# The order in which the four sums of weights are loaded in the second block

## What was changed

For each pair SyncE issued the loads of the next pair's sums in the order 1, 2 and, after some loads of attention, 3, 0. Now it issues 0, 1 and, after the same loads, 2, 3. The waits of each load, its data and its slot are the same; the code is common to all four blocks, and loads of attention stand between the halves only in the second block.

```diff
                     if more:
+                        load_sum(q + 1, 0)
                         load_sum(q + 1, 1)
-                        load_sum(q + 1, 2)
                     if blk == SEVEN[0] and p == 2:
                         load_rest(first + 1)
                     if blk == SEVEN[0] and p == 3:
                         load_kT(first + 2)
                     if more:
+                        load_sum(q + 1, 2)
                         load_sum(q + 1, 3)
-                        load_sum(q + 1, 0)
```

## The computation

```python
x = attn_out.transpose(0, 2, 1, 3).reshape(B * S, H * D)   # 3072 tokens x 512
h = x @ w_in                                               # 512 x 2048
g = where(h >= 1, h, where(h <= -1, 0, (h + 1) ** 2 / 4))
x2 = g @ w_out                                             # 2048 x 512
...
# second layer: x2 @ w2_in (512 x 1024), softmax-weighted, normalised, @ w2_out
```

## Baseline

| what | value |
|---|---|
| time, median of 3 runs | 842.45 us (842.28 to 844.89) |
| profiled execution: time, span | 841.4 us, 839.6 us |
| TensorE matmuls busy | 832.1 us, 99% |
| VectorE, ScalarE, GpSimd busy | 65%, 42%, 35% |
| granted TensorE clock | 1.0 of full speed |
| loads of a sum (`s<-w_sums`) | 128 of 256 KB, 3.2 us median from issue to landing |

### Profiler output for the unedited kernel

The page is one execution under the profiler, slowest core; times in us unless marked ns, Lnnn a source line. Parts: engine busy times, 40 slices in busy tenths (PEclk is TensorE's granted clock), DMA queues, the critical chain, the costliest instruction groups (busy, mean ns, idle before and its releaser), DMA issues.

```text
span 839.6 us, 15184 instructions
## 1 busy us (share of the span) xinstructions
PE 832.1 (99%) x5876; PEld 711.1 (85%) x5876; DVE 545.0 (65%) x1020; ACT 355.6 (42%) x557; POOL 294.9 (35%) x278
## 2 busy tenths in 40 slices
PE   9999999999999999999999999999999999999998
PEld 7788888888898889888888988888888888888886
DVE  5655666675755486455855453667889888898831
ACT  2444442332422143222423133355567767666632
POOL 2777655454223343235222122237431123211000
PEclk9999999999999999999999999999999999999999
DMA  9933447864444534444444304210175544555351
GB/s 341 385 133 133 142 160 253 273 238 154 152 139 136 166 114 148 143 151 139 139 151 121 123 11 151 101 49 3 54 233 170 183 139 151 166 182 169 123 182 57
DMA packets 75592, 129.21 MB, mean 154 GB/s; under 512 B 7552, under 2 KB 25984, under 8 KB 75520
## 3 DMA queue, kind: packets, MB, share of 16 engines
q1 hardware_dynamic: 74944, 127.71, 46.7%
q10 hardware_dynamic: 576, 0.52, 0.2%
HBM read 94.65 MB, written 33.55 MB: 153 GB/s over the span
## 4 chain that ended last, share of the span: by engine, by line
PE 98%; DMA 1%; SPq 0%; issue 0%; ACT 0%; DVE 0%
PE acc L726 32%; PE h L615 19%; PE o_ps L1586 16%; PE p L1478 14%; PE h L696 10%; PE att L558 2%; DMA s<-w_sums 1%; PE att L572 1%; PE att L590 1%; PE h L546 1%; PE acc L747 1%; PE att L582 1%; PE att L546 1%; PE acc L558 0%; PE h L713 0%; PE att L538 0%
## 5 line engine op out<-in xcount | busy, mean ns | idle before, releaser
L726 PE MATMUL acc<-g_hi,w 128*128 128x512 f32 x768 | 257.3, 396 | 0.0
L726 PEld LDWEIGHTS acc<-g_hi,w 128*128 128x128 f32 x768 | 144.2, 188 | 32.4 <-issue 1.2
L726 PE MATMUL acc<-g_lo,w 128*128 128x512 f32 x384 | 149.9, 390 | 0.0
L1076 DVE TENSOR_TENSOR h<-h 128x256 f32<-128x256 f32 x192 | 79.9, 423 | 104.0 <-ACT h L770 51.1
L1244 POOL TENSOR_TENSOR g_lo<-g_raw,g_hi 128x512 fp32r<-128x512 f32 x48 | 65.0, 1353 | 138.9 <-ACT g_hi L770 138.7
L840 ACT ACTIVATE g_raw<-g_raw,half_bias 128x512 f32<-128x512 f32 x48 | 34.8, 726 | 179.7 <-DVE g_raw L1063 179.7
L1244 POOL TENSOR_TENSOR g_lo<-gate_odd,g_hi 128x512 fp32r<-128x512 f32 x48 | 64.4, 1342 | 123.4 <-ACT g_hi L770 123.3
L615 PE MATMUL h<-x_hi,s 128*128 128x256 f32 x512 | 93.0, 281 | 3.1 <-DMA s<-w_sums 3.1
L615 PEld LDWEIGHTS h<-x_hi,s 128*128 128x128 f32 x512 | 79.9, 189 | 5.1 <-DMA s<-w_sums 3.5
L726 PEld LDWEIGHTS acc<-g_lo,w 128*128 128x128 f32 x384 | 72.2, 188 | 12.8
L696 PE MATMUL h<-x_hi,w 128*128 128x512 f32 x248 | 81.6, 390 | 0.0
(11 more groups left out here) (152 smaller groups left out, 1645.6 us busy)
## 6 DMA issues: line engine op xcount, KB each, us to landing
s<-w_sums SPq DMA_DIRECT2D x128, 256.0 KB, 3.2
z<-zq SPq DMA_DIRECT2D x24, 512.0 KB, 2.8
zt<-z SPq DMA_DIRECT2D x92, 128.0 KB, 3.0
kT<-in_kT SPq DMA_DIRECT2D x24, 256.0 KB, 3.8
q<-in_q SPq DMA_DIRECT2D x24, 256.0 KB, 3.8
v<-in_v SPq DMA_DIRECT2D x24, 256.0 KB, 3.2
w_sums<-s_made SPq DMA_DIRECT2D x6, 1024.0 KB, 4.6
x2T<-y SPq DMA_DIRECT2D x24, 256.0 KB, 2.8
```

The lines of the kernel that those rows point to most:

```text
L726: last = mm(acc[m][:, :], ww, gg[:, f % 2, :], start=f == 0 and t == 0, stop=f == FT1 - 1 and t == 2)
L1076: tt(out, of_product(p), other, ALU.add).then_inc(sem["taken1"], 1)
```

## Expected

The prediction took TensorE to bound the whole kernel, busy 832.1 of 839.6 us. Removing its two stops, 1.47 and 1.66 us, gave 842.45 - 3.1 = 839.3 us, range 838.0 to 841.8.

## On the chip

The kernel now needs 0.61% less time.

The kernel takes 838.05 us after the change (837.80 to 838.31, six executions) and 843.04 us before it (841.99 to 844.89, six). The ratio is 0.9939 with a 95% interval of 0.9926 to 0.9951: faster by 0.6%, 5.0 us between the medians. The executions also lie closer together: 0.5 us from lowest to highest after, 2.9 us before.

The account below looks back on a forecast made before the run.

Parts of the forecast that it names:

- What bounds, and what is removed: Second block: TensorE, busy 832.1 of 839.6 us, stops for sum 0 at product 7 of pairs 2 and 3; both stops go.
- Nothing given back: Around pairs 2 and 3: nothing is added, sums 2 and 3 should land in time, and little should be given back.
- the feared stops: Some pairs: sums 2 and 3 land late behind attention loads, two or three 1.5 us stops, 843.5 us; slower given 0.04.
- VectorE and GpSimd were said to wait for TensorE: At the stops in the second block: both engines wait for TensorE, so little of the 3.1 us should be given back.
- The size of a stop: Ahead of product 7 in the second block: 1.47 us for pair 2 and 1.66 us for pair 3, 3.13 us together.
- the gain is thus both stops, 3.1 us: Pairs 2 and 3, second block: removing both waits for sum 0 gains their idle time, 842.45 - 3.1 = 839.3 us.

## Afterwards

### Why the prediction named the right mechanism and too small a gain

The prediction was a gain of 3.1 us, 842.45 to 839.3 us; measured were 5.0 us, 843.04 to 838.05 us.

**What bounds, and what is removed: right.** It said that TensorE sets the end and that in the second block it stops twice for data, 1.47 and 1.66 us, both times for sum 0 of a pair (pairs 2 and 3, counted from 0), which was issued last of the four. After the change the trace has no stop for a sum, TensorE's 836.2 us span is all but full, and the new order in those two pairs alone took the kernel from 843.12 to 838.68 us, 4.4 of the 5.0 us, while the new order in all other pairs left it at 842.79 us. The main cause of the gain is that sum 0 of these two pairs is now on hand when product 7, which reads it, comes. For pair 2 it is issued as the first of four loads instead of the fourth. For pair 3 it is issued at 139.50 instead of 148.24 us, no longer behind the load of sum 2, which waited for its slot until 145.83. That wait the prediction had left out; it spoke only of the loads of attention ahead of sum 0.

**Nothing given back: right.** Sums 2 and 3, now the late ones, landed in time in every pair of the execution traced; the feared stops for them did not appear, and no other engine made TensorE wait between 105 and 510 us. One reason given for it was read loosely: VectorE and GpSimd were said to wait for TensorE, but GpSimd's long waits before (31.8 us between 105 and 175) were for ScalarE.

**The size of a stop: wrong.** The step that failed is "the gain is thus both stops, 3.1 us". The term was taken from the idle time in one trace of one execution, and nothing was added for what a stop costs besides; the measured gain is 5.0 us (4.1 to 6.2 by the interval). The runs showed parts that the term left out:

- The slower start. The 12 matmuls behind a stop took 1.70 us instead of 1.43, so two stops cost 0.5 us on top; 3.13 + 0.54 is the 3.7 us by which the trace after is faster in this stretch.
- The clock. In 21 of 39 executions of the kernel before the mean granted clock was 0.998 or less of full speed, and these took 844.13 us in the median; the other 18 took 842.12 us. 2.0 us in about half of the executions is about 1.1 us on average, an estimate. With both stops removed none of 10 executions was at the lower clock (four with the new order in the two pairs, six with the full change). Of the two stops that of pair 3 seems to matter more: left alone it came with the lower clock in 5 of 9 executions, that of pair 2 left alone in none of 5; but these are few, and the stop of pair 2 lengthened to 2.8 us came with it in 3 of 10. The profiled execution of before had kept its clock, so its trace could not show this, and where the others lost theirs no trace shows. An execution with a stop lengthened to 2.8 us did show a loss: half speed behind the stop, 1.5 us. So in a kernel that TensorE fills, not only its waits and its work move the end, but its clock too.
- A longer stop in other executions, and a third one. The stops at these two places were between 1.2 and 2.1 us in the traces taken; and product 7 of pair 1 waited 0.2 and 0.6 us in two of the four traces where its sums kept the old order. With the new order in pairs 2 and 3 alone the stop cost 0.45 us in the trace, most of the 0.6 us by which that kernel falls short of the full change; a kernel with the new order in pairs 1, 2 and 3 and no other was not timed.

4.1 us between the executions of before that kept the clock and the kernel after (842.12 to 838.05), and 1.1 us of clock, make 5.2 us, near the 5.0 measured. The pairs fit too. With pair 2's stop removed alone the kernel gained 1.9 us, against 1.47 + 0.27 = 1.7 us; with pair 3's removed alone it gained 3.1 us, against 1.66 + 0.27 = 1.9 us and the 1.1 us of clock. The share of the clock alone is an average over executions, not a row of a trace, and it is argued, not shown: an execution at the lower clock may have had a longer stop as well.

**The range**, 838.0 to 841.8 us from 842.45 before, followed from the term: a gain of 0.7 to 4.5 us, with more room below 3.1 us than above, since a late load could appear elsewhere. The 5.0 us lie beyond it. That the 838.05 us themselves lie just inside is luck, as the kernel before came out at 843.04 us this time. There was a hint against so little room above: the three times of before spread from 842.28 to 844.89 us, and the profiled execution, 841.4 us, lay below all of them, so its trace was that of a fast execution.

### What to carry to other kernels

Loads in one queue go out in the order of the program, so order them by when they are wanted, and put those that wait for something else behind the ones that don't. (The Trainium skill, "DMA: Bandwidth & Descriptors", section "Rules for kernel authors", says to issue a transfer early and wait for it late; here that is sum 0 of pair 3, whose issue moved from 148.24 to 139.50 us.) When the bounding engine stops for data and nothing else would stop it in its place, the idle time in one trace can be too low a figure for what its removal gives (3.1 us here, of 5.0): add the slower start behind it, and if the timed executions spread and the profiled one is at their low end, look at the granted clock of each before giving a range.

### What was not expected of the hardware

A stop of TensorE of 2.8 us can, but need not, be followed by a stretch at half clock: behind stops of 2.73 and 2.81 us one execution kept 1.00 and the other fell to 0.50, and was back at full clock some four us after it had begun again. With a stop lengthened so in pair 3, 7 of 10 executions had a mean of 0.998 or less, with one in pair 2, 3 of 10. What decides it in a single execution is open. The kernel before, with two stops of 1.5 and 1.7 us in its trace (1.9 and 2.1 us in that of a kernel with the same two stops left), had such a mean in 21 of 39 executions, though TensorE was 99% busy; with the stops removed none of the six was below 0.999.
